# Two chained expert layers behind a linear-attention scan: tiles of 512 token columns, and a different placement of four attention heads in PSUM

### What does this kernel compute?

```python
# attention: B, H, S, D = 4, 8, 768, 48
for t in range(S):
    cur = einsum('bhd,bhe->bhde', u * k[t], v[t])
    y[t] = einsum('bhd,bhde->bhe', r[t], state + cur)
    state = w[t][..., None] * state + einsum('bhd,bhe->bhde', k[t], v[t])
x = y as (3072 tokens, 384)
# first expert layer, w_in 384 x 2048, w_out 2048 x 384
h = x @ w_in
g = where(h >= 1, h, where(h <= -1, 0, (h + 1) ** 2 / 4))
x = g @ w_out
# second expert layer, same shapes
h = x @ w_in
out = (h * sigmoid(1.702 * h)) @ w_out
```

### Which lines change?

Full tiles have four chunks (512 columns) instead of three. The first layer has eight tiles of 1, 2, 3, 3, 3, 4, 4 and 4 chunks, the second six tiles of four. FINISH gives a chunk of a four-chunk tile every fourth step. VectorE's masking and its adding of the own term move to 0.65 and 0.8 of the way.

The attention result of a chunk lay in one PSUM bank. Now pairs 0 and 1 lie in the upper half of that bank and pairs 2 and 3 in the lower half of the next one, and in pairs 2 and 3 the two heads write each other's rows. The products with the state go through the pairs in the order 0, 2, 1, 3. Since the next bank also holds scores and the state update, TensorE waits for the last chunk's result to be read before it writes scores, and ScalarE and VectorE wait for one another around the reads.

```diff
@@ -12,10 +12,9 @@
 NJ = H // 2
 C = 128
 CW = C + 1
-CPT = 3
+CPT = 4
 N = CPT * C
 TILES = B * S // N
-TPB = S // N
 CHUNKS = B * S // C
 CPB = S // C
 KC = DM // P
@@ -49,7 +48,7 @@
         return self.index * FS + f
 
 
-FIRST_SIZES = (1, 2) + (CPT,) * 7
+FIRST_SIZES = (1, 2, 3, 3, 3, 4, 4, 4)
 RAW_TILES = 1
 
 
@@ -68,7 +67,8 @@
 
 
 
-FINISH = [-1, 5, 12] + [FS * t + f for t in range(RAW_TILES, len(FIRST_SIZES) - 1) for f in (1, 6, 11)]
+SPREAD = {2: (5, 12), 3: (1, 6, 11), 4: (0, 4, 8, 12)}
+FINISH = [-1] + [FS * t + f for t in range(len(FIRST_SIZES) - 1) for f in SPREAD[FIRST_SIZES[t + 1]]]
 
 
 def between(c, share):
@@ -95,6 +95,11 @@
     return c - c // CPB
 
 
+def out_rows(j, hh):
+
+    return HEADS[hh if j < 2 else 1 - hh]
+
+
 def restarts(c):
     return c % CPB == 0
 
@@ -107,7 +112,7 @@
 
 
 def build(nc, rkw_in, v_in, u_in, v_first_in, weights_in, out):
-    x1_dram = nc.dram_tensor("x1_scratch", (TILES, P, KC * N), F32, kind="Internal").ap()
+    x1_dram = nc.dram_tensor("x1_scratch", (CHUNKS, P, KC, C), F32, kind="Internal").ap()
     x2_dram = nc.dram_tensor("x2_scratch", (CHUNKS, P, KC, C), F32, kind="Internal").ap()
 
     with ExitStack() as ctx:
@@ -168,8 +173,9 @@
         w_flag = sb("w_flag", [1, 1], I32)
         acc_ps = [ctx.enter_context(nc.psum_tensor(f"acc{n}", [P, 512], F32)) for n in range(KC)]
         h_ps = [ctx.enter_context(nc.psum_tensor(f"hid{n}", [P, 512], F32)) for n in range(2)]
-        x_ps = [ctx.enter_context(nc.psum_tensor(f"att{n}", [P, 512], F32)) for n in range(3)]
-        a_banks, y_bank, u_bank = (x_ps[2], x_ps[0]), x_ps[1], x_ps[2]
+        att_ps = ctx.enter_context(nc.psum_tensor("att", [P, 3 * 512], F32))
+        x_ps = [att_ps[:, n * 512:(n + 1) * 512] for n in range(3)]
+        a_banks, y_bank, u_bank = (x_ps[2], x_ps[0]), att_ps[:, 768:1280], att_ps[:, 1280:1536]
 
         def nc_sem(name):
             return ctx.enter_context(nc.semaphore(name))
@@ -193,7 +199,7 @@
 
             def raw_place(s):
 
-                return (5, 2, 4, 3, 1, 0)[(raws * FS - 1 - s) % 6]
+                return (7, 3, 5, 4, 1, 0)[(raws * FS - 1 - s) % 6]
 
             def slot_hi_at(n):
 
@@ -395,9 +401,8 @@
                         wait(sp, load_hi_done, loads[t.index] - 1)
                         wait(sp, load_lo_done, loads[t.index] - 1)
                         if t.mlp == 0:
-                            src = x1_dram[t.first // CPT].rearrange("p (m n) -> p m n", m=KC)
-                            for m in range(KC):
-                                sp.dma_start(x_in[:, m, :], src[:, m, :]).then_inc(x_loaded, 16)
+                            for k in range(CPT):
+                                sp.dma_start(x_in[:, :, k * C:(k + 1) * C], x1_dram[t.first + k]).then_inc(x_loaded, 16)
                             return
                         wait(sp, stored, 16 * stores[max(i.index for i in tiles if i.mlp == 0 and i.first < t.first + CPT) + 1])
                         for k in range(CPT):
@@ -553,6 +558,7 @@
                             wait(act, h_done, t.step(0) - FS)
                             wait(act, x_moved, moves(t.first))
                         wait(act, y_done, c + 1)
+                        wait(act, u_done, kept(c + 1))
                         groups = KC if c == 0 else NJ
                         y = y_bank[:, 0:groups * C].rearrange("p (j c) -> p j c", j=groups)
                         if t.raw:
@@ -713,6 +719,8 @@
                     def next_state(c):
 
                         wait(dve, u_done, kept(c) + 1)
+                        wait(dve, x_raw_done, min(c + 1, raw_chunks))
+                        wait(dve, x_hi_done, c + 1 - raw_chunks)
                         wait(dve, suffix_done, c + 2)
                         u = u_bank[:, 0:NJ * HP].rearrange("p (j e) -> p j e", j=NJ)
                         total = after[:, :, 0:1].to_broadcast([P, NJ, HP])
@@ -796,8 +804,8 @@
                                   ("result_lo", lambda c: FINISH[c] + 1, range(raw_chunks, CHUNKS)),
                                   ("own", lambda c: between(c, 0.38), range(1, CHUNKS)),
                                   ("suffix", lambda c: between(c - 1, 0.38), range(2, CHUNKS)),
-                                  ("scores", lambda c: between(c, 0.56), range(1, CHUNKS)),
-                                  ("add_own", lambda c: between(c, 0.75), range(1, CHUNKS)),
+                                  ("scores", lambda c: between(c, 0.65), range(1, CHUNKS)),
+                                  ("add_own", lambda c: between(c, 0.8), range(1, CHUNKS)),
                                   ("queries", lambda c: FINISH[c - 1], range(2, CHUNKS)))
 
                     if chunked:
@@ -872,6 +880,7 @@
                         wait(pe, k_dec_done, c + 1)
                         wait(pe, state_ready, kept(c))
                         if c > 0:
+                            wait_result(pe, c - 1)
                             wait(pe, k_nat_ready, kept(c + 1))
                         for j in range(NJ):
                             cols = slice(j * C, (j + 1) * C)
@@ -889,22 +898,24 @@
                         wait_v(pe, c)
                         if not restarts(c):
                             wait(pe, state_ready, kept(c))
-                            for j in range(NJ):
+                            for j in (0, 2, 1, 3):
                                 cols = slice(j * C, (j + 1) * C)
                                 for hh, rows in enumerate(HEADS):
-                                    nc.tensor.matmul(y_bank[rows, cols], state[rows, j, :], r_dec[b][rows, cols],
-                                                     start=j == 0, stop=False, skip_group_check=True)
+                                    nc.tensor.matmul(y_bank[out_rows(j, hh), cols], state[rows, j, :], r_dec[b][rows, cols],
+                                                     start=j % 2 == 0, stop=False, skip_group_check=True)
                         if c == 0:
                             wait(pe, v_first_loaded, 16)
                         for j in range(KC if c == 0 else NJ):
                             cols = slice(j * C, (j + 1) * C)
-                            for hh, rows in enumerate(HEADS):
+                            for hh in range(2):
+                                rows = out_rows(j, hh)
                                 if c == 0:
-                                    nc.tensor.matmul(y_bank[rows, cols], v_first[:, hh * KC + j, :], a_sb[:, hh, KC * C:NT],
-                                                     start=j == 0, stop=False, skip_group_check=True)
+                                    g = HEADS.index(rows)
+                                    nc.tensor.matmul(y_bank[rows, cols], v_first[:, g * KC + j, :], a_sb[:, 1 - g, KC * C:NT],
+                                                     start=j % 2 == 0, stop=False, skip_group_check=True)
                                 h = 2 * j + hh
                                 last = nc.tensor.matmul(y_bank[rows, cols], vv[b][:, h * HP:(h + 1) * HP],
-                                                        a_sb[:, hh, cols], start=c > 0 and restarts(c) and j == 0, stop=True,
+                                                        a_sb[:, hh, cols], start=c > 0 and restarts(c) and j % 2 == 0, stop=True,
                                                         skip_group_check=True)
                         last.then_inc(y_done, 1)
                         if keeps(c):
...
```

More of the change, by code:

```diff
@@ L1058, in _ @@
                             sp.wait_ge(y_kept, (g + 1) * C)
-                            dst = x1_dram[bass.ds(b * TPB + c // CPT, 1)].rearrange("o p (m n) -> (o p) m n", m=KC)
-                            to = slice((c % CPT) * C, (c % CPT + 1) * C)
+                            dst = x1_dram[bass.ds(g, 1)].rearrange("o p m n -> (o p) m n")
+                            to = slice(0, C)
                             for hh in range(2):
-                                o = hh * HP
+                                o = HEADS[hh].start
                                 for j in range(KC):
-                                    sp.dma_start(dst[o:o + D, j, to], y_chunk[o:o + D, j, :]).then_inc(y_stored, 16)
-                                sp.dma_start(dst[o + D:o + HP, :, to], y_chunk[o:o + D, KC, :]).then_inc(y_stored, 16)
+                                    q = out_rows(j, hh).start
+                                    sp.dma_start(dst[q:q + D, j, to], y_chunk[o:o + D, j, :]).then_inc(y_stored, 16)
+                                q = out_rows(KC, hh).start
+                                sp.dma_start(dst[q + D:q + HP, :, to], y_chunk[o:o + D, KC, :]).then_inc(y_stored, 16)
                             sp.wait_ge(inputs_loaded, 32)
@@ L1190 @@
     v_first = np.zeros((C, 2, KC, HP), np.float32)
-    v_first[:, :, :, D:] = v[0, 2 * KC:, 0:C].reshape(2, C, HP - D, KC).transpose(1, 0, 3, 2)
```

(4 more changed lines are left out.)

### What did one profiled run look like?

One profiled execution on the slowest core, in us unless ns is written; L12 is line 12 of the kernel. 1 busy time (PEld: TensorE's weight loads), 2 busy tenths in 40 slices (PEclk: granted clock), 3 DMA queues, 4 the chain that ended last, 5 costly groups with the idle time before them and its releaser, 6 DMA issues.

```text
span 932.6 us, 16599 instructions
## 1 busy us (share of the span) xinstructions
PE 915.5 (98%) x6326; PEld 888.8 (95%) x6326; DVE 522.3 (56%) x995; ACT 441.2 (47%) x912; POOL 121.5 (13%) x99
## 2 busy tenths in 40 slices
PE   7899999999999999999999999999999999999996
PEld 4799999999999999999999999999999999999996
DVE  5899866666666666666447743434343433434332
ACT  3676655555555455545457633333333333333332
POOL 4544221111121211111003300000000000000000
PEclk9999999999999999999999999999999999999999
DMA  9542422321422323212034500001010101010000
GB/s 364 211 143 96 118 73 68 92 71 64 143 83 61 100 67 94 67 68 64 5 89 133 153 1 29 23 1 51 1 52 1 51 1 52 1 52 1 26 1 28
DMA packets 37828, 65.18 MB, mean 70 GB/s; under 512 B 2992, under 2 KB 26480, under 8 KB 37744
## 3 DMA queue, kind: packets, MB, share of 16 engines
q1 hardware_dynamic: 37744, 64.07, 21.3%
HBM read 52.36 MB, written 9.44 MB: 66 GB/s over the span
## 4 chain that ended last, share of the span: by engine, by line
PE 95%; DMA 2%; SPq 1%; DVE 1%; issue 1%; ACT 0%; DVEq 0%; ACTq 0%
PE acc L961 43%; PE hid L934 42%; PE att L906 3%; PE att L879 2%; PE att L895 2%; DMA rkw<-in_rkw 2%; PE att L916 1%; PE acc L957 1%; PE att L866 1%; SPq L362 0%; PE hid L929 0%; DVE suffix L657 0%; PE acc L929 0%; ACT w_hi L522 0%; ACT squares L541 0%
## 5 line engine op out<-in xcount | busy, mean ns | idle before, releaser
L934 PE MATMUL hid<-x_r,w_hi 128*128 128x384 f32 (+1 forms) x1536 | 383.4, 331 | 0.0
L934 PEld LDWEIGHTS hid<-x_r,w_hi 128*128 128x128 f32 x1536 | 274.8, 188 | 0.1
L961 PE MATMUL acc<-g_hi,w_hi 128*128 128x384 f32 (+1 forms) x768 | 260.1, 339 | 0.0
L961 PE MATMUL acc<-g_lo,w_hi 128*128 128x384 f32 (+1 forms) x768 | 254.3, 331 | 0.0
L934 PE MATMUL hid<-x_r,w_raw_r 128*128 128x384 f32 (+1 forms) x768 | 254.3, 331 | 0.0
L961 PE MATMUL acc<-g_hi,w_raw_r 128*128 128x384 f32 (+1 forms) x768 | 254.3, 331 | 0.0
L766 DVE TENSOR_TENSOR g_lo<-act_r,g_hi 128x384 fp32r<-128x384 f32 (+1 forms) x256 | 152.4, 595 | 77.1 <-ACT g_hi L569 76.9
L569 ACT ACTIVATE g_hi<-act_r 128x384 fp32r<-128x384 f32 (+1 forms) x256 | 132.4, 517 | 126.8 <-DVE act_r L760 73.1
L760 DVE TENSOR_TENSOR act_r<-hid,act_r 128x384 f32<-128x384 f32 x128 | 71.4, 558 | 164.7 <-ACT act_r L595 164.5
L961 PEld LDWEIGHTS acc<-g_hi,w_hi 128*128 128x128 f32 x768 | 144.3, 188 | 4.4 <-issue 0.7
L595 ACT ACTIVATE act_r<-hid 128x384 f32<-128x384 f32 x128 | 63.0, 492 | 179.0 <-PE hid L934 178.9
(11 more groups left out here) (76 smaller groups left out, 568.4 us busy)
## 6 DMA issues: line engine op xcount, KB each, us to landing
rkw<-in_rkw SPq DMA_DIRECT2D x23, 770.5 KB, 4.6
vv<-in_v SPq DMA_DIRECT2D x24, 640.0 KB, 4.3
w_raw<-in_weights SPq DMA_DIRECT2D x32, 384.0 KB, 5.3
x_scratch<-acc_out SPq DMA_DIRECT2D x24, 192.0 KB, 2.5
rkw<-x_scratch SPq DMA_DIRECT2D x24, 192.0 KB, 3.5
out<-acc_out SPq DMA_DIRECT2D x7, 576.0 KB, 3.3
x_r<-x_r SPq DMA_DIRECT2D x46, 48.0 KB, 2.6
out<-acc_out SPq DMA_DIRECT2D x3, 192.0 KB, 1.9
```

Of the source, the lines that this page charges most:

```text
L934: last = nc.tensor.matmul(h, w, x[:, kc, part, 0:t.width], start=kc == 0 and n == 0, stop=kc == KC - 1 and n == 2)
L961: last = nc.tensor.matmul(acc, w, g[:, f % WR, 0:t.width], start=f == 0 and n == 0, stop=f == FS - 1 and n == 2)
```

### How long did it take before?

| | |
|---|---|
| time, three runs | 934.93 us (934.91 to 936.2) |
| profiled execution | 934.21 us, span 932.6 us |
| granted TensorE clock in the span | 0.998 of full speed |
| TensorE matmul busy | 915.5 us, 98% |
| VectorE busy, ScalarE busy | 522.3 us (56%), 441.2 us (47%) |
| chain that ended last | TensorE 95%, of it 43% down projection, 42% up projection, 9% attention |
| VectorE, scores masked (128x512) | x48, 691 ns each |
| VectorE, own term added (128x128) | x192, 343 ns each |
| TensorE idle, all recorded waits together | 9.5 us, none over 2.8 us |

### Faster or slower?

The kernel now needs 1.7% less time.

The changed kernel takes 918.77 us (917.77 to 919.35, four runs) against 934.92 us in the same measurement: a ratio of 0.9825, 95% interval 0.9808 to 0.9842, or 16.2 us less. The forecast was 921.4 us, range 914.5 to 925.

The account below looks back on a forecast made before the run. TensorE, 98% busy, was taken to bound the kernel almost everywhere. From 934.9 us, 11.5 for fewer matmuls and 3 for state products came off, and 0.5 and 0.5 were added: 921.4 us, range 914.5 to 925.

Parts of the forecast that it names:

- the product with the state: TensorE's 16 instructions per chunk, 64 ns each: crossed heads use all four 64x64 quadrants; 3 us saved was taken.
- The fixed cost of a matmul: TensorE's layer matmuls: 0.417 ns a column plus 13.3 ns each; 864 fewer matmuls save 11.5 us, all on the path.
- the bound: Most the state products could save: 9.3 us over 20 chunks, at the 35 ns pace of the closest attention matmuls.
- lost alternation of halves: Value products lose an alternation of halves between pairs 1 and 2: +1 us at most.
- the tail: Kernel's end: a copy and a store of 512 columns in place of 384 add some 0.5 us.
- The way to a slower kernel: TensorE notices VectorE's fuller step: 2 us stall in each of 12 chunks of four-chunk tiles, 947 us; slower: 0.03.
- 4.1 us of work: VectorE's masking (2 x 691 ns) and own term (8 x 343 ns) in one 4.1 us step; TensorE expected not to notice.

### Why the forecast of 921.4 us held, and which of its terms were off

The kernel was forecast faster by 13.5 us, range 914.5 to 925, and measured 918.77 us, 16.2 us faster. Two separate causes make that gain. Tiles of 512 columns need 864 fewer matmuls, each with a fixed cost of 13.3 ns: with the wide tiles and no head crossed the kernel took 926.7 us, 8.1 us under the kernel before. And the crossed heads let four small matmuls run at once in the product with the state: with the heads crossed and tiles of 384 columns it took 928.37 us, 6.4 us less. The mechanisms were the forecast's. The sizes of its terms were in part off, and the errors partly cancelled: the product with the state saved 5.4 us more than was taken for it, and a start-up loss that had no term took 2.4 us back.

The trace of each kernel divides into three stretches: up to the first matmul of the first tile of 384 columns, from there to the start of the last matmul, and behind it. One profiled execution of each, in us:

| kernel | first wide tile starts at | from there to the last matmul | behind it |
|---|---|---|---|
| before | 100.58 | 824.29 | 7.7 |
| wide tiles, no head crossed | 101.96 | 813.31 | 8.6 |
| heads crossed, tiles of 384 | 100.87 | 817.85 | 7.7 |
| both | 100.88 | 806.92 | 8.7 |

In the middle stretch the two parts save 11.0 and 6.4 us, and together 17.4: there they add.

**The fixed cost of a matmul.** From 120 ns at 256 columns and 173.3 ns at 384 the forecast drew a line, 0.417 ns a column and 13.3 ns a matmul, and read 227 ns at 512 from it. The trace after has nine in 907.80 - 905.76 = 2.04 us, 226.7 ns. So 4,320 x 173.3 - 864 x 173.3 - 2,592 x 226.7 = 11.3 us of fixed costs are saved (11.5 were forecast), and 15 state products with 0.42 us each make 6.3; 17.6 in all, against the 17.4 us of the middle stretch.

**The product with the state.** This is the term that was mis-sized. The forecast took 3 us and held 9.3 for the bound, since it was unsure whether the two instructions of a matmul, back to back in one quadrant, already used all the overlap there was. They did not. The 16 instructions went from 1.02 to 0.60 us, 37.5 ns each, close to the 35 ns taken for the bound; over 20 chunks that is 8.4 us. The trace shows why: before, two start together and the last starts 0.8 us after the first; afterwards four start together and the last starts 0.4 us after. The other 0.2 us, from the last start to the value products, is the same in both. What sets the duration in these kernels is how much the busiest quadrant has to do. Uncrossed, two quadrants have four matmuls each; crossed, four quadrants have two each. The order of issue is no part of it: with the heads crossed and the pairs in order 0, 1, 2, 3 the product took 0.61 us and four still started together. Nor is a change of bank between pairs: with the two banks and no head crossed it took 1.03 us, and the kernel 925.66 us.

The Trainium skill, TensorEngine Tiling (Array Packing), Key Properties, says that "Different tiles can execute LdWeights and Matmul in parallel"; the counts of two and of four at once agree. The Trainium skill, TensorE: Matmul & The Clock Gate, in Part 3 on packing small matmuls, has matmuls in strict FIFO order without reordering. The run with the pairs in order does not fit that: its first eight instructions are for two quadrants only, and still four start within 0.1 us, where uncrossed heads, with the same first eight, show two. The measurement decides here; the records do not name the quadrant, so which matmul goes ahead of which stays open.

**The start-up.** The forecast counted all 20 products in its bound and had no term for the first 100 us, where five of them lie. There the kernel with both parts and the two with one part each have the added waits and VectorE's moved stages too. With these and no head crossed the first wide tile starts 1.4 us later than before. Crossing the heads gives back 1.1 of its 2.1 us, so that with both parts, and with the heads alone, that tile starts 0.3 us later than before; TensorE's recorded waits grew from 9.5 to 12.0 us. Each of the two single kernels bears that loss, which is why their gains, 8.1 and 6.4, sum to less than the 16.2 us of both. These are single executions, and the spans of the changed kernel's executions go from 915.9 to 917.5 us, so they place the loss but do not fix its tenths. Its cause stays open. One part was tried: adding the own term had moved one step later, behind a weight split, and the second state product waited 2.00 us instead of 0.62. With the moved stages put back for two chunks that wait was 0.62 us again and the time 918.09 us, no different; all waits then summed to 12.2 us. The added waits were not taken out by themselves. Both engines are nearly full there: between 60 and 100 us TensorE is busy for 39.6 us before and 38.2 after, VectorE for 37.8 and 35.7.

**Small terms.** For the value products the forecast held up to 1 us, and 0.5 in its sum, for a lost alternation of halves; they took 1.03 us a chunk as before, so nothing. For the tail it added 0.5 us; from the last matmul's start to the end of the span it was 932.6 - 924.87 = 7.7 us before and 916.5 - 907.80 = 8.7 after, 1.0 us. The ScalarE copy of 512 columns took 0.60 us instead of 0.49, and the last stores carry a third more.

**The way to a slower kernel.** VectorE masks and adds the own term in one step of a four-chunk tile. The forecast put that at 4.1 us of work, from the recorded durations, in a step as long, and gave TensorE no stall from it, as the hidden banks are two steps deep. That it gave none is borne out: the waits of TensorE after the change are all in the first 100 us. The 4.1 us were not: from start to start the two stages take 345.24 - 341.84 = 3.4 us, since consecutive records of VectorE overlap, and the activations of the step, which the forecast left out, come on top. Its price for that way was off by a little as well: 12 stalls of 2 us on top of 921.4 give 945.4 us, not 947.

### What carries over to other kernels?

Read the cost of a matmul at two widths from the trace, starts against starts, and split it into a part for each column and a fixed part; wider tiles save the fixed part times the matmuls that go. Where matmuls use 64x64 of the array, count the work of each quadrant: here the busiest one set the time, so let the heads' rows cross until all four have the same. Here the quadrants that share output rows also had different banks; whether they need them was not tried. Price such a saving stretch by stretch, and give the waits that a change adds a term of their own: in the first 100 us the products saved 2.1 us, and the first wide tile still started 0.3 us later than before.

### What did the runs show of the hardware that was not expected?

Four 64x64 matmuls of 128 fp32 columns run at once where two did: 16 instructions in 0.60 us against 1.02. With the pairs in order, where the first eight instructions are for two quadrants only, four still started within 0.1 us, and the product took 0.61 us; the order in which the quadrants are fed hardly mattered at this size.

After the same idle time of 2.0 us, ahead of the same product, the granted clock stayed at 1.00 in one execution and was 0.57 from 46 to 50 us in another, whose kernel differs only in the order of four pairs. The work in that stretch took 1.6 us longer, which is most of the difference between the two kernels' times, 920.66 and 918.77 us; without the clock beside it it would have been put down to the order.
